# Two routed feed-forward layers in steps of up to three tiles, with the first product split

**Profile.** How to read it: one execution, slowest core, us unless ns; L and a number is a source line. 1 busy time by engine, 2 the same in 40 slices (tenths; PEclk the granted TensorE clock), 3 DMA queues, 4 the chain that set the end, 5 groups by cost and what they waited for, 6 DMA issues and landing times.

```text
span 373.7 us, 10323 instructions
## 1 busy us (share of the span) xinstructions
PE 349.8 (94%) x3278; PEld 340.3 (91%) x3279; DVE 206.2 (55%) x537; ACT 136.9 (37%) x285; POOL 164.8 (44%) x294
## 2 busy tenths in 40 slices
PE   6789999899999999999999997899999999999990
PEld 5679989789999999999999996799999999999990
DVE  5877776878885545555555593835015554155110
ACT  4567776124552122212222341034215555155210
POOL 4999981435563333332222262426224544344311
PEclk9999999899999999999999999899999999999997
DMA  7989775689994111001102401197199995681100
GB/s 246 415 341 310 284 267 200 194 282 391 390 396 146 43 43 43 30 34 43 43 26 72 177 26 34 35 336 249 44 310 350 317 350 174 258 317 37 31 23 18
DMA packets 31472, 68.41 MB, mean 183 GB/s; under 512 B 5525, under 2 KB 21188, under 8 KB 31312
## 3 DMA queue, kind: packets, MB, share of 16 engines
q1 hardware_dynamic: 27696, 57.76, 43.4%
q0 software_dynamic: 3744, 10.23, 8.4%
HBM read 59.15 MB, written 10.14 MB: 185 GB/s over the span
## 4 chain that ended last, share of the span: by engine, by line
PE 83%; DMA 6%; DVE 3%; POOL 3%; issue 1%; ACT 1%; SPq 1%; POOLq 0%; ACTq 0%; DVEq 0%
PE p_h L1263 37%; PE p_o L1285 29%; DMA w_sb<-in_moe_w 3%; PE p_x L1133 3%; PE p_y L1159 3%; PE p_sc L1174 3%; PE p_xt L1240 2%; DMA nat<-in_rkv 2%; PE p_y L1144 1%; PE p_o L1094 1%; PE p_kv L1123 1%; DMA xg<-x_rows,src_idx 1%; POOL prod L554 1%; POOL prod L552 1%; PE p_sl L1207 1%
## 5 line engine op out<-in xcount | busy, mean ns | idle before, releaser
L1263 PE MATMUL p_h<-xT,w_sb 128*128 128x128 f32 x1296 | 149.3, 275 | 1.5 <-ACT xT L685 1.0
L1263 PEld LDWEIGHTS p_h<-xT,w_sb 128*128 128x128 f32 x1296 | 148.3, 192 | 2.2 <-issue 1.3
L1026 DVE SCALAR_TENSOR_TENSOR h_lo<-p_h,h_hi 128x512 fp32r<-128x512 f32 x54 | 37.4, 692 | 79.1 <-ACT h_hi L788 78.0
L1043 DVE CUSTOM_DVE_ANT_0 lg_prod<-y_row,wg_all 128x384 f32<-128x384 f32 x112 | 55.7, 553 | 41.7 <-ACT y_row L798 41.6
L1285 PE MATMUL p_o<-w_hi,h_hi 128*128 x216 | 75.2, 348 | 0.0
L788 ACT ACTIVATE h_hi<-p_h 128x512 fp32r<-128x512 f32 x54 | 32.3, 598 | 112.1 <-PE p_h L1263 112.1
L1285 PE MATMUL p_o<-w_hi,h_lo 128*128 x216 | 73.0, 338 | 0.0
L1285 PE MATMUL p_o<-w_lo,h_hi 128*128 x216 | 73.0, 338 | 0.0
L595 POOL TENSOR_TENSOR dst_mark<-zeros 128x1 f32<-128x1 f32 x54 | 14.8, 273 | 106.2 <-DVE y_row L1043 67.9
L874 DVE TENSOR_TENSOR w_lo<-w_raw,w_hi 128x1024 fp32r<-128x1024 f32 x36 | 42.0, 1221 | 7.5 <-ACT w_hi L685 7.5
L595 POOL TENSOR_TENSOR src_mark<-zeros 128x1 f32<-128x1 f32 x54 | 19.7, 365 | 48.3 <-PE p_xt L1240 33.0
(11 more groups left out here) (183 smaller groups left out, 360.1 us busy)
## 6 DMA issues: line engine op xcount, KB each, us to landing
w_sb<-in_moe_w SPq DMA_DIRECT2D x12, 1536.0 KB, 10.6
w_raw<-in_moe_w SPq DMA_DIRECT2D x12, 1536.0 KB, 10.7
nat<-in_rkv SPq DMA_DIRECT2D x11, 576.0 KB, 8.0
krT<-in_kr_by_dim SPq DMA_DIRECT2D x12, 512.0 KB, 7.0
x_rows<-x_rows SPq DMA_DIRECT2D x12, 192.0 KB, 3.0
out<-zeros SPq DMA_DIRECT2D x1, 2304.0 KB, 16.3
wg_all<-in_moe_w_gate_by_expert SPq DMA_DIRECT2D x1, 1536.0 KB, 8.0
xg<-x_rows,src_now POOLq DMA_INDIRECT x27, 4.0
```

What stands on the lines that cost most here:

```text
L1026: stt(h_lo[:, at, :], p_h[n][:, :, :], 0.0, h_hi[:, at, :].bitcast(F32), ALU.max, ALU.subtract).then_inc(h_ready[layer], 1)
L1043: last = nv.tensor_tensor_reduce(out=lg_prod[:, n, :], in0=y_row[par][:, 0:DM], in1=wg2_all[:, e, :], op0=ALU.mult, op1=ALU.add, scale=1.0 ...
L1263: last = mm(p_h[half][:, f, :], w1_sb[place][:, c, col:col + P], xT[:, c, :], start=(c == 0), stop=(c == DC - 1))
```

**Old kernel.**

| what | value |
|---|---|
| time, median of 3 | 376.99 us (376.7 to 377.21) |
| the profiled execution | 375.66 us, its span 373.7 us |
| TensorE busy | 349.8 us, 94% of the span; granted clock 0.985 |
| VectorE, ScalarE, GpSimd busy | 206.2, 136.9, 164.8 us |
| the chain that ended last | TensorE 83%; w1 products 37%, w2 products 29% of the span |
| 121 to 215 us (middle of layer one) | TensorE busy 94.0 of 94.0 us, VectorE 51.4, DMA 0.16 |
| 280 to 310 us (layer two, one tile an expert) | TensorE busy 30.0 of 30.0 us, DMA 0.97 |
| one tile to the next in both layers | 9.91 us |
| tiles of the experts in order, layer one | 1, 1, 11, 2 |
| tiles of the experts in order, layer two | 3, 1, 1, 1, 2, 1, 1, 2 |

**Computes.**

```python
def _moe_ref(x, modality_id, w_gate, modality_bias, w1, w2):
    # N, D, E, F = 1536, 384, 8, 1024
    logits = x @ w_gate + modality_bias[modality_id]
    e_idx = np.argmax(logits, axis=1)
    ...
    for e in range(E):
        mask = e_idx == e
        ...
        h = np.maximum(x[mask] @ w1[e], 0.0)
        out[mask] = gate_w[mask, None] * (h @ w2[e])

def reference(**kwargs):
    attn_out = _attn_ref(**attn_kwargs)
    B, H, S, D = attn_out.shape
    x = np.ascontiguousarray(attn_out.transpose(0, 2, 1, 3)).reshape(B * S, H * D)
    x = _moe_ref(x=x, **moe_kwargs)
    return _moe2_ref(x=x, **moe2_kwargs)   # logits = x @ w_gate, same h and out, capacity
```

**Patch.** A step now holds up to three tiles of one expert, and the table has a code for each step: the expert, the number of tiles, whether it is alone (one tile, of an expert with no other step), and whether the next step begins another expert. A step that is alone multiplies by w1 as before. Any other step multiplies x by w1 as three products of split parts, over all its columns at once (256 or 384), which needs x and w1 split as well: the high parts on ScalarE, the low parts on VectorE, w1 into one buffer. Splits for the next expert now stand in the last step of an expert. The w2 products go tile by tile into two banks. Logits of a step's earlier tiles are made at the end of that step, those of its last tile in the next. TensorE's program holds the step once, in a loop; before, it had four copies of a tile. Gathers and scatters go by steps; the order of work ahead of a layer's first tile changes on VectorE.

```diff
     N = B * S
     T = P
     NT = N // T
-    NSLOT = NT + E - 1
-    AHEAD = 2
-    NX = NSLOT + 1 + AHEAD
+    SUB = 3
+    NK = (NT + SUB - 1) // SUB
+    NSTEP = E + (N - E) // (SUB * T)
+    NXS = NSTEP + 1
+    NX = SUB * NXS
+    CODES = 16 * 2 * E + 15
...
+        def fields(eng, what):
+            number = eng.snap(what >> 4, min_val=0, max_val=2 * E)
+            subs = eng.snap((what >> 2) & 3, min_val=0, max_val=SUB)
+            alone = eng.snap((what >> 1) & 1, min_val=0, max_val=1)
+            splits = eng.snap(what & 1, min_val=0, max_val=1)
+            return number, subs, alone, splits
+        def all_steps(eng, layer, now, step, first, one_copy=False):
             eng.wait_ge(plan_known, layer + 1)
-            def one(j, par):
-                what = load_code(eng, layer, j) if code_next is None else eng.snap(code_next, min_val=0, max_val=4 * E + 1)
-                tile(layer, j, par, what)
             what = load_code(eng, layer, 0)
-            last = eng.value_load(last_tile[layer][0:1, 0:1], min_val=0, max_val=NSLOT - 1)
-            if before is not None:
-                before()
-            tile(layer, 0, 0, what)
-            count = eng.snap(last + 1, min_val=1, max_val=NSLOT)
-            with eng.If(count > 1):
-                one(1, 1)
-            with eng.Fori(1, (NSLOT + 1) // 2) as i:
-                with eng.If(2 * i < count):
-                    one(2 * i, 0)
-                    with eng.If(2 * i + 1 < count):
-                        one(2 * i + 1, 1)
+            last = eng.value_load(last_step[layer][0:1, 0:1], min_val=0, max_val=NSTEP - 1)
+            first(what)
+            count = eng.snap(last + 1, min_val=1, max_val=NSTEP)
+            if one_copy:
+                eng.reg_mov(now, what)
+            def one(s, what):
+                def load_next():
+                    eng.reg_mov(now, load_code(eng, layer, s + 1))
+                    return eng.snap(now, min_val=0, max_val=CODES)
+                step(layer, s, what, load_next)
+            if not one_copy:
+                one(0, what)
+            with eng.Fori(0 if one_copy else 1, NSTEP) as s:
+                with eng.If(s < count):
+                    one(s, eng.snap(now, min_val=0, max_val=CODES))
             return last
         block = ctx.enter_context(nc.Block())
...
+                def in_order(place, w2, w1):
+                    if multi is None:
+                        w2(place)
+                        w1(place)
+                    else:
+                        with sp.If(multi < 1):
+                            w2(place)
+                            w1(place)
+                        with sp.If(multi > 0):
+                            w1(place)
+                            w2(place)
...
+            def gathers(layer, s, subs):
+                pool.wait_ge(x_turned[layer], SUB * s)
+                wait_pos(pool, src_copied[layer], 3 * (s - 1))
+                mark(src_mark, src_copied[layer])
+                gp.tensor_copy(src_now[:, :], src_idx[layer][:, bass.ds(SUB * s, SUB)]).then_inc(src_copied[layer], 1)
+                pool.wait_ge(src_copied[layer], 3 * (s - 1) + 2)
+                for u in range(1, SUB):
+                    pool.wait_ge(x_gathered[u][layer], 16)
+                mark(src_mark, src_copied[layer])
+                gather(layer, 0, src_now[:, 0:1])
+                for u in range(1, SUB):
+                    with pool.If(subs > u):
+                        gather(layer, u, src_now[:, u:u + 1])
...
+            def x_high(layer, s, u, bank, count):
+                act.wait_ge(x_turned[layer], SUB * s + u + 1)
+                copy(xT_hi[:, :, u * T:(u + 1) * T], by_chunk(bank)).then_inc(xT_high[layer], count)
...
+            def hidden_high(layer, s, n):
+                per = FC // (2, 4, 8)[n - 1]
+                for k in range(FC // per):
+                    act.wait_ge(h_made[layer], FC * s + (k + 1) * per)
+                    sa.activation(h_hi[:, k * per:(k + 1) * per, 0:n * T],
+                                  p_h[k % 4][:, 0:per * n * T].rearrange("p (f t) -> p f t", f=per),
+                                  ACT.Relu).then_inc(h_high[layer], per)
...
+                with act.If(alone_next > 0):
+                    x_alone(layer, s + 1, p_xt)
+                    with act.If(splits > 0):
+                        w1_not_split(g_next)
+                with act.If(alone_next < 1):
+                    for u in range(SUB):
+                        if u + 1 < SUB:
+                            with act.If(subs_next > u + 1):
+                                x_high(layer, s + 1, u, p_xt, 1)
+                        with act.If(subs_next == u + 1):
+                            x_high(layer, s + 1, u, p_xt, SUB - u)
+                        with act.If(splits_w1 > 0):
+                            by_place(act, g_next, w1_high_piece(u))
+                with act.If(splits > 0):
+                    by_place(act, g_next, split_high)
+                if isinstance(s, int):
...
-                ch.do(ts(enum[:, :], eslot[:, :], base[:, 0:1], None, ALU.add))
-                stt(code[layer][:, :], enum[:, :], 2.0, split[:, :], ALU.mult, ALU.add)
-                ts(last_tile[layer][:, :], ends[:, E:E + 1], -1.0, None, ALU.add).then_inc(plan_known, 1)
+                    for n in range(NPC):
+                        by_place(dve, dve.snap(dve.snap(now, min_val=0, max_val=CODES) >> 4, min_val=0, max_val=2 * E), w1_low_piece(n))
...
+            def end_logits(s, es):
+                if es[0] == 0:
+                    dve.wait_ge(wg2_spread, 16)
+                    dve.wait_ge(y_scaled[0], scaled_before(s + 1))
+                    dve.wait_ge(row_mid, (SUB - 1) * (s + 1))
+                for e in es:
+                    last = row_logit(0, e)
+                if es[-1] == E - 1:
+                    last.then_inc(row_ready, 1)
+            def mid_logits(s, n):
+                dve.wait_ge(wg2_spread, 16)
+                for u in range(n - 1):
+                    dve.wait_ge(y_scaled[0], scaled_before(s) + u + 1)
+                    if u == 0:
+                        wait_pos(dve, row_ready, s)
+                    else:
+                        dve.wait_ge(row_mid, (SUB - 1) * s + u)
+                    for e in range(E):
+                        last = row_logit(n - 1 - u, e)
+                    last.then_inc(row_mid, 1 if u < n - 2 else SUB - 1 - u)
...
+            def x_low(layer, s, u, bank, count):
+                dve.wait_ge(xT_high[layer], SUB * s + u + 1)
+                tt(xT_lo[:, :, u * T:(u + 1) * T], bank[:, 0:DM].rearrange("p (c t) -> p c t", t=T),
+                   xT_hi[:, :, u * T:(u + 1) * T].bitcast(F32), ALU.subtract).then_inc(xT_ready[layer], count)
...
+            def first(layer):
+                def of(what):
+                    _, subs, alone, _ = fields(dve, what)
+                    nv.memset(h_base[:, layer:layer + 1], 0.0).then_inc(h_ready[layer], FC)
+                    with dve.If(alone > 0):
+                        x_alone(layer, 0)
+                        if layer == 0:
+                            w1_not_split(0)
+                    with dve.If(alone < 1):
+                        for n in range(1, SUB + 1):
+                            with dve.If(subs == n):
+                                for u in range(n):
+                                    x_low(layer, 0, u, p_first[u], 1 if u < n - 1 else SUB - u)
+                        if layer == 0:
+                            for n in range(NPC):
+                                w1_low_piece(n)(0, 0)
+                    if layer == 1:
+                        split_gates(1)
+                return of
...
+            split_gates(0)
             split_low(0, 0)
-            last = all_tiles(dve, 0, tile)
-            last_places(last)
...
+            last = all_steps(dve, 0, now, step, first(0))
...
+                def hidden_alone(g, place):
+                    pe.wait_ge(xT_high[layer], SUB * s + SUB)
+                    pe.wait_ge(h_ready[layer], lows_before(s))
                     pe.wait_ge(w1_loaded[place], ((g >> 1) + 1) * 16)
                     for half in range(2):
-                        wait_pos(pe, h_ready[layer], 2 * j - 1 + half)
                         for f in range(FH):
-                            col = (half * FH + f) * P
                             for c in range(DC):
-                                last = mm(p_h[half][:, f, :], w1_sb[place][:, c, col:col + P], xT[:, c, :],
+                                col = (half * FH + f) * P
+                                last = mm(p_h[half][:, f * T:(f + 1) * T], w1_sb[place][:, c, col:col + P], xT[:, c, :],
                                           start=(c == 0), stop=(c == DC - 1))
-                        last.then_inc(h_made[layer], 1)
...
+                def hidden_wide(n):
+                    per = FC // (4, 8)[n - 2]
```

(94 more changed lines are left out.)

580 lines of the change are left out of this document (360 added, 220 removed).

**Effect.** Change in run time: +5.3%.

The changed kernel takes 400.12 us (median of 4 runs, 395.52 to 401.6), the kernel before 376.93 us on the same chip: 23 us slower where 5 us faster was forecast. Two of the four runs, 401.54 and 401.6 us, count as slow, being over 1.5% above the fastest, and the ratio of 1.0534 (95% interval 1.0482 to 1.0586) is that of the other two, which are 20 us slower than the kernel before.

A forecast was written before the change was run, and what follows sets the result against it. TensorE was taken to bound both layers. Wide steps were to save 22.6 us, with 17.5 us given back, mostly at the seams: 5 us gained, 372 us predicted, between 364 and 382.

The forecast's parts named there:

- registers, branches and weight loads that arrive late: Small costs with no place in the kernel given, forecast to add about 1 us.
- The gain: Wide steps, three split w1 products: 3.45 us saved per three-tile step, 2.2 per two-tile step, four of each, 22.6 us.
- products of 256 columns would cost as much as those of 384: Two-tile steps: weight load sets the pace at 0.175 us, 4 us more each, about 388 us; slower overall had chance 0.19.
- Steps of one tile: Three times a lone tile precedes a wide step, shorter than the x and w1 split chain: 1 to 1.5 us each, 4 us.
- The forecast wait for VectorE's marks: Layer one's start: first w1 products wait for VectorE's gates and w2 split; with a longer plan, 4.5 us.
- Between the layers: From layer one's end to layer two's first product: 4 us for late logits, 4 us for plan and splits.
- The chain of logits: Between the layers: last but one tile's eight logits come behind a w2 split, then scatter and logits load: 4 us.
- The plan: Start of layer two: the plan grows by 1 us, part of the 4 us there.
- the splits: Start of layer two: w1 split (3.5 us) and x splits precede the first product; with the plan's growth, 4 us.

**Why the prediction was wrong.**

**The main cause.** The change put a program with many branches and waits on TensorE, and TensorE's sequencer, which feeds the array, could no longer stay ahead of it. The prediction gave "registers, branches and weight loads that arrive late" 1 us; this is the step that failed. The profile shows 16.1 us (12.0 in a second profile of the same kernel) in which TensorE stood still and waited for no other engine, 0.2 us before. A branch takes TensorE 0.07 or 0.2 us (about 0.05 us on the other engines), and it went through 230 of them where it went through 106. Put into the old kernel with no work added, nine skipped branches and six more waits a tile took it from 376.2 to 398.5 us, 22.3 us, while the six waits alone cost nothing (376.3 us). With the steps kept but the split of the products undone the changed kernel took 417.6 us, so the loss lies in the steps and their program and not in the split.

The Trainium skill, page "Advanced Engine Details and Errata", section "Control Flow Timing", gives about 108 ns for a compare-and-branch. The traces here do not agree with it: they have 0.07 or 0.2 us on TensorE and about 0.05 us elsewhere, so the longer of TensorE's two is about twice that figure.

**The gain was sized nearly right.** The prediction had 3.45 us for a step of three tiles and 2.2 us for one of two, 22.6 us in all. Measured in the middle of layer one they were 3.2 us (26.5 in place of 29.7) and 1.2 us (18.6 in place of 19.8). With the split undone the kernel was 17.5 us slower than with it, by the medians, so the split was worth about that net of the waits for its own preparation. The fear that products of 256 columns would cost as much as those of 384, the strongest way to a loss that the prediction named, did not come true: the 72 products of 256 columns of a step started 0.12 us apart, those of 384 columns 0.173 us.

**Steps of one tile.** Here the cause shows most. The prediction left them at 9.9 us but for 1 to 1.5 us ahead of a wide step, 4 us in all. The five in layer two took 11.8 to 13.2 us each, 63.1 us in sum where five of 9.9 are 49.6: 13.5 us. 3.0 us of these are two waits for VectorE's w1 split ahead of a wide step and 1.4 us is a wait for a gather; the rest is TensorE's own: 1.3 to 1.6 us idle behind the last product of three of them, and up to 0.5 us ahead of the turning of x. For this reason that layer became 8.1 us longer where some 5 us shorter was implied. Together with the two in layer one they lost 23.3 us, which is 19 of the 31 us between the forecast and this profile. A step of two or three tiles has about the same branches, but it has two or three tiles of products over which to hide them.

**The start of layer one.** The forecast wait for VectorE's marks was right in kind and size (4.3 us measured, 4.5 forecast). But undoing it gained nothing: with the marks first the kernel took 399.7 us, as TensorE then stood 4.3 us in the next branch. From the first product to the third tile's, the changed kernel lost another 9.8 us that the prediction had at 1 to 1.5: code that runs for the first time (a branch of 2.1 us), the 48 half products at half clock (7.57 in place of 5.62 us), the w1 split (1.97 us) and the longer steps themselves.

**Between the layers.** 8 us were forecast, 14.6 us measured, in three parts. The chain of logits behind a w2 split, a scatter and the load of all logits was there as described, but mis-sized: the sum of the logits began 10.2 us behind the last scaled tile, 3.5 us before, so 6.7 us where 4 were forecast. The plan took 1.3 us longer, 1 forecast. From the end of the plan to the first product it took 9.4 us, 2.8 before: 6.6 us where 3 were forecast for the splits. In this profile the splits did not end last: TensorE sat in one branch for 4.54 us and began 3.8 us after the last part of x was there. In a second profile of the same kernel (398.6 us in place of 401.5) that branch was 0.37 us, and then the splits did end last: the first product waited 0.97 us for them, and the third part was 3.6 us. Making the w1 split early gave 1.3 us at most.

**The long branches** are a cost that comes and goes. In this profile an instruction load of 16 KB lies inside the branch of 4.54 us, and where the branch was short, the load was over before it began. The Trainium skill, page "Runtime: NRT & Kernel Launch", section "Instruction fetch mechanics", has that a taken branch to code outside the engine's current window has to fetch it before the engine goes on. The traces agree: all 29 branches of more than 1.4 us in the traces of this study, up to 7.2 us, have such a load in them or running as they start. The two longest, 6.3 and 7.2 us in layer one, came when the code for wide steps was put first and nothing else was changed; three of four runs of that kernel took 407 to 410 us, the fourth 398.6. What sets the length of one such wait stays open: it was 0.5 us in one profile with the weight loads held back and 1.6 us in another. Long branches are not what the branches in the old kernel cost: the longest there was 0.42 us.

**The clock** had no term in the prediction. The granted clock was at half in and behind several waits, and the products that fell into these stretches took longer: 7.57 in place of 5.62 us for the first 48 half products, 14.0 and 14.7 us in place of 12.3 for the 72 of the first wide step of each layer, 6 us in all. These come on top of the waits, as their consequence. Small products that kept TensorE busy between the layers raised the clock there (0.70 in place of 0.53), and the kernel was not faster (394.9 against 393.4 us); but a longer branch in that profile may hide a gain.

**What stays open.** All edits but one that misplaced a split gave 391.0 us together. The 15 us that remain are likely the branches that the step needs, the logits chain and the waits for the w1 split; how they divide was not measured. The old kernel with branches has 243 more than before, the changed kernel 124 more, so its 22.3 us shows the mechanism and its size for a tile; carried over by the number of branches it is, as an estimate, 11 us of the loss, and not all of it. In the changed kernel itself the totals are weak evidence: with six waits fewer in a step it took 395.1 us, which is 5 us less by the medians with runs that overlap, and with eight more 399.9 us. Only the idle times behind steps of one tile (0.68, 1.28 and 1.64 us with fewer, as many and more waits) follow the number of waits in both directions.

**What to carry to other kernels.**

An engine that is busy 94% of the time at its array may have little room in its instruction stream: here nine branches of 0.2 us and six waits in a tile of 9.9 us cost 0.83 us. Before control flow is put on it, count the branches of the shortest step, at 0.2 us each on TensorE as measured here, and hold them against the time of the products that must hide them: the shortest step loses first, although the gain comes from the longest. To find such a loss, look for waits put down to "issue" and at the durations of the engine's branches, and put the branches alone into the fast kernel. Undoing one wait at a seam shows little when another stands right behind it, and one profile of a kernel whose long branches vary shows one case of several: profile it twice.

**What was not expected of the hardware.**

- A branch on TensorE took 0.07 or 0.2 us, on VectorE, ScalarE and GpSimd 0.03 to 0.08 us. Six more waits in a tile cost nothing in the old kernel (376.3 us); in the changed one six fewer cut an idle time of 1.28 us to 0.68.
- A branch over code that had hardly run took 0.4 to 7.2 us, and 4.54 or 0.37 us in two executions of one kernel. In the first of these a load of 16 KB of instructions lay inside the branch, in the second ahead of it.
- While VectorE subtracted the split of w2 (3.5 us), GpSimd's small operations took five times as long, 1.03 and 1.18 us in place of 0.18 to 0.2, and the next gather is issued behind them:

```profile
301.39 3.50 DVE L1069 TENSOR_TENSOR w_lo<-w_raw,w_hi 128x1024 fp32r<-128x1024 f32 x3 [0.97 <-ACT w_hi L797]
301.64 1.03 POOL L666 TENSOR_TENSOR src_mark<-zeros 128x1 f32<-128x1 f32 x1 [1.92 <-issue]
302.61 1.18 POOL L695 COPY src_now<-src_idx 128x3 int32 x1
```

The Trainium skill, page "GPSIMD Engine Reference", section "Key points", has that GpSimd shares its interfaces to the on-chip memory with VectorE and contends with VectorE instructions that have two inputs there, as this one has; the rows agree with it. No run here takes the split away to show it.
